# Moving low-part subtractions from VectorE to GpSimd in the tile loop of an attention and MLP kernel

## The edit

In the tile loop GpSimd makes the low parts of the odd g chunks and of x, which VectorE made before (that of the turned probabilities was on GpSimd already). Its order in a head becomes: low parts of v, of q, of the turned probabilities, of the even g, of k, of x (every second head), of the odd g. On VectorE the normalisation of the next head comes ahead of the odd rectifier. Up-products alternate between two PSUM banks from tile 1 on, so that each waits for the rectifier two chunks back. In tile 0 VectorE still makes the low parts, with that of x ahead of the transposes.

```diff
--- before.py
+++ after.py
@@ -312,7 +312,9 @@
 
         def up_bank(first_tile, j):
 
-            return acc[3] if first_tile and j == 0 else h_ps
+            if first_tile:
+                return h_ps if j else acc[3]
+            return pt_ps if j % 2 else h_ps
 
         def score_parts(b):
 
@@ -696,19 +698,27 @@
                 nc.gpsimd.tensor_tensor(v[:, :, 1, :], raw(u, c % 2)[:, V0:].rearrange("p (b d) -> p b d", b=BLOCKS),
                                         v[:, :, 0, :].bitcast(F32), ALU.subtract).then_inc(v_lo_done, 1)
 
-            def lo_kq(u, c):
-
+            def lo_q(u, c):
 
                 b, low = c % 2, slice(HEAD_DIM, P)
                 src = raw(u, b)
                 pool.wait_ge(kq_hi_done, kq_count(u))
                 nc.gpsimd.tensor_tensor(kq_hi[b][low, Q0:], src[low, Q0:V0], kq_hi[b][low, Q0:].bitcast(F32),
                                         ALU.subtract).then_inc(q_lo_done, 1)
-                pool.wait_ge(q_lo_done, kq_count(u))
+
+            def lo_k(u, c):
+
+                b = c % 2
+                src = raw(u, b)
                 if not isinstance(u, int) or u > KQ_FIRST:
                     pool.wait_ge(scores, u)
                 nc.gpsimd.tensor_tensor(k_lo, src[:, 0:Q0], kq_hi[b][:, 0:Q0].bitcast(F32),
                                         ALU.subtract).then_inc(k_lo_done, 1)
+
+            def lo_kq(u, c):
+                lo_q(u, c)
+                pool.wait_ge(q_lo_done, kq_count(u))
+                lo_k(u, c)
 
             def lo_unit(u, c):
                 lo_v(u, c)
@@ -764,17 +774,32 @@
                 nc.gpsimd.tensor_tensor(g_lo[:, j % 2], g_raw[:, :], g_hi[:, j % 2].bitcast(F32), ALU.subtract)\
                     .then_inc(g_lo_done, 1)
 
+            def lo_x(u, c, x_at):
+                pool.wait_ge(x_hi_done, u + 1)
+                m = bass.ds(x_at + (c // 2) * TOK, TOK)
+                nc.gpsimd.tensor_tensor(x_lo[:, m], x_raw[:, m], x_hi[:, m].bitcast(F32), ALU.subtract)\
+                    .then_inc(x_lo_done, 2)
+
             def tile(t, attention):
+                if isinstance(t, int):
+                    x_at = parity(t + 1) * KT * TOK
+                else:
+                    x_at = pool.snap(parity(t + 1) * (KT * TOK))
                 for c in range(HEADS):
                     u = (t + 1) * HEADS + c
                     more = attention == 2 or c < HEADS - 2
                     if more:
                         lo_v(u + 2, c + 2)
+                        pool.wait_ge(v_lo_done, pv_count(u + 2))
+                        lo_q(u + 2, c + 2)
+                        pool.wait_ge(q_lo_done, kq_count(u + 2))
                     lo_pt(u, c % 2)
                     lo_g(t, 2 * c)
                     if more:
-                        pool.wait_ge(g_lo_done, t * CH1 + 2 * c + 1)
-                        lo_kq(u + 2, c + 2)
+                        lo_k(u + 2, c + 2)
+                    if c % 2:
+                        lo_x(u, c, x_at)
+                    lo_g(t, 2 * c + 1)
 
             pool.wait_ge(w_lo_done, W1_UNITS)
             nc.gpsimd.memset(pt_turned[:, :, :], 0.0).then_inc(turned_cleared, 1)
@@ -905,7 +930,10 @@
 
                 n = t * CH1 + j
                 h = up_bank(first_tile, j)
-                if not first_tile or j >= 2:
+                if not first_tile:
+
+                    pe.wait_ge(g_done, n - 1)
+                elif j >= 2:
                     pe.wait_ge(g_done, n)
                 if first_tile:
                     pe.wait_ge(w_lo_done, 2 * j + 1)
@@ -1001,6 +1029,7 @@
             mix_early(PAIRS - 1, 0)
             mix_early(PAIRS - 1, 1)
             tile(0, 2)
+            pe.wait_ge(g_done, CH1)
             with pe.Fori(1, TILES - 2) as t:
                 tile(t, 2)
             tile(TILES - 2, 1)
@@ -1635,14 +1664,18 @@
                         empty_y(t - 1)
                     if attention:
                         sum_x(u, c, x_at)
-                    bend(t, 2 * c + 1, first)
+                    if first:
+                        bend(t, 2 * c + 1, first)
                     if more:
                         normalise(u + 1, (c + 1) % 2)
-                    lo_g(t, 2 * c + 1)
+                    if first:
+                        lo_g(t, 2 * c + 1)
+                        if c % 2:
+                            split_x_pair(u, c, x_at)
+                    else:
+                        bend(t, 2 * c + 1, first)
                     if more and u + 1 >= TURNED:
                         turn_probs(u + 1)
-                    if attention and c % 2:
-                        split_x_pair(u, c, x_at)
 
 
             nc.vector.memset(row_sum[:, :, :, 1], 1e-9)
```

## The computation

```python
def _attn_ref(q, k, v, mem_k, mem_v):           # 4 batches, 8 heads, 768 tokens, 64 wide
    for c in range(seq // 32):                  # chunks of 32 queries, 16 keys left, 8 right, 8 memory keys
        scores = scale * np.matmul(q_c, k_full.transpose(0, 1, 3, 2))
        a = np.exp(scores - np.max(scores, axis=-1, keepdims=True))
        a = a / (np.sum(a, axis=-1, keepdims=True) + 1e-09)
        out[:, :, c_start:c_end] = np.matmul(a, v_full)

def _moe_ref(x, w_in, w_out, alpha):            # 3072 x 512, inner width 2048
    h = x @ w_in
    g = np.maximum(h, 0.0) + alpha * np.minimum(h, 0.0)
    return g @ w_out

def _moe2_ref(x, w_a, w_b, w_out):              # inner width 1536
    return ((x @ w_a) * (x @ w_b)) @ w_out
```

## The kernel as it stood

| | before |
|---|---|
| median of 3 runs | 1162.72 us (1161.33 to 1163.44) |
| profiled execution | 1159.26 us, span 1157.5 us |
| PE busy | 1138.6 us, 98% |
| DVE busy | 901.5 us, 78% |
| ACT busy | 644.5 us, 56% |
| POOL busy | 354.4 us, 31%, all of it in the first half of the span |

### One profiled run, no edit

How to read it: one execution, slowest core, us unless ns; L and a number is a source line. 1 busy time by engine, 2 the same in 40 slices (tenths; PEclk the granted TensorE clock), 3 DMA queues, 4 the chain that set the end, 5 groups by cost and what they waited for, 6 DMA issues and landing times.

```text
span 1157.5 us, 18795 instructions
## 1 busy us (share of the span) xinstructions
PE 1138.6 (98%) x6006; PEld 1033.0 (89%) x6007; DVE 901.5 (78%) x2162; ACT 644.5 (56%) x1502; POOL 354.4 (31%) x333
## 2 busy tenths in 40 slices
PE   9999999999999999999999999999999999999998
PEld 7999999999999999999999888888888888888887
DVE  6888888887878888888744689899466898566675
ACT  7876655555655556656434555565445565444453
POOL 6996555554555545545135000000000000000000
PEclk9999999999999999999999999999999999999999
DMA  8353212112212121121201564667412157312054
GB/s 292 121 187 102 67 63 84 66 61 69 68 53 88 61 89 61 61 90 42 70 31 37 193 217 148 217 253 257 161 37 73 37 200 264 136 37 73 1 179 167
DMA packets 35800, 130.72 MB, mean 113 GB/s; under 512 B 3472, under 2 KB 7952, under 8 KB 33424
## 3 DMA queue, kind: packets, MB, share of 16 engines
q1 hardware_dynamic: 34528, 128.14, 32.5%
q10 hardware_dynamic: 1200, 1.70, 0.4%
HBM read 106.24 MB, written 23.59 MB: 112 GB/s over the span
## 4 chain that ended last, share of the span: by engine, by line
PE 92%; POOL 3%; DVE 2%; issue 1%; ACT 1%; DMA 0%; SPq 0%; POOLq 0%; DVEq 0%; ACTq 0%
PE bank L808 14%; PE bank L810 14%; PE bank L809 14%; PE bank L816 10%; PE bank L815 10%; PE bank L814 10%; PE pair_ps L816 5%; PE pair_ps L815 5%; PE pair_ps L814 5%; PE pair_ps L899 2%; PE pair_ps L828 2%; POOL w_first L720 1%; DVE pt_turned L1552 1%; POOL kq L710 0%; DMA y_stage<-w 0%
## 5 line engine op out<-in xcount | busy, mean ns | idle before, releaser
L1212 ACT ACTIVATE g_neg<-bank 128x384 f32<-128x384 f32 x128 | 62.8, 491 | 126.3 <-PE bank L810 125.8
L816 PE MATMUL bank<-yc,ws 128*128 128x512 f32 x324 | 126.0, 389 | 0.0
L815 PE MATMUL bank<-yc,ws 128*128 128x512 f32 x324 | 126.0, 389 | 0.0
L814 PE MATMUL bank<-yc,ws 128*128 128x512 f32 x324 | 126.0, 389 | 0.0
L1552 DVE STREAM_TRANSPOSE pt_turned<-prob 32x128 f32<-32x128 f32 x384 | 115.5, 301 | 4.6
L1596 DVE SCALAR_TENSOR_TENSOR g_raw<-g_neg,al,bank 128x384 f32<-128x384 f32 x128 | 78.5, 613 | 46.6 <-ACT g_neg L1212 42.4
L1182 ACT ACTIVATE prob<-prob,neg_max 96x128 f32<-96x128 f32 x220 | 85.7, 391 | 44.2 <-DVE neg_max L1526 43.9
L1390 ACT ACTIVATE p_split<-p_all 128x512 fp32r<-128x512 f32 x126 | 77.2, 630 | 53.2 <-PE bank L816 39.3
L808 PE MATMUL bank<-x_hi,w_first 128*128 (+1 forms) x256 | 87.9, 343 | 13.1 <-DVE x_lo L1580 12.8
L1820 DVE TENSOR_TENSOR p_split<-p_all,p_split 128x512 fp32r<-128x512 f32 x126 | 84.9, 684 | 12.9 <-ACT p_split L1390 12.5
L1220 ACT ACTIVATE g_hi<-g_raw 128x384 fp32r<-128x384 f32 x128 | 67.3, 526 | 49.5 <-DVE g_raw L1596 45.4
(11 more groups left out here) (196 smaller groups left out, 3210.8 us busy)
## 6 DMA issues: line engine op xcount, KB each, us to landing
wo_parts<-wo_dram SPq DMA_DIRECT2D x42, 768.0 KB, 4.7
u_raw<-units SPq DMA_DIRECT2D x53, 576.0 KB, 3.7
wr<-w_ab SPq DMA_DIRECT2D x18, 1024.0 KB, 5.0
wo_dram<-wo_stage SPq DMA_DIRECT2D x14, 768.0 KB, 8.5
y_dram<-y_stage SPq DMA_DIRECT2D x6, 768.0 KB, 4.4
out<-o_stage SPq DMA_DIRECT2D x9, 512.0 KB, 4.8
y_stage<-w SPq DMA_DIRECT2D x16, 256.0 KB, 3.0
wr<-y_dram SPq DMA_DIRECT2D x8, 512.0 KB, 5.5
```

Source lines behind the costliest of these rows:

```text
L814: nc.tensor.matmul(out_ap, w_hi, m_hi, start=first, stop=False, skip_group_check=True)
L815: nc.tensor.matmul(out_ap, w_hi, m_lo, start=False, stop=False, skip_group_check=True)
L816: return nc.tensor.matmul(out_ap, w_lo, m_hi, start=False, stop=True, skip_group_check=True)
```

## Measured

New time over old: 0.9768, so faster.

The kernel after the change takes 1134.68 us (4 runs, 1133.65 to 1135.27) against 1162.03 us for the kernel before (4 runs, 1158.42 to 1163.44): a ratio of 0.9768, with a 95% interval from 0.9744 to 0.9792, or 27 us less. The forecast was 1145 us with a range from 1140 to 1153 us. The profiled execution took 1134.74 us with a span of 1132.9 us, where before it was 1157.5 us.

A forecast was written before the change was run, and what follows sets the result against it. TensorE, busy for 98% of the span, was taken as the bound. 1162.7 less 12.8 (waits for x_lo) less 4.9 (half clock) plus 1 (stray waits) gave 1146, taken as 1145 us, range 1140 to 1153 us.

The forecast's parts named there:

- The wait for x_lo: At tile starts: TensorE waits for x_lo of the last head pair, 12.8 us in 6 waits, and all of it should go.
- The half clock: Behind three of the six waits: stretches at granted clock 0.83 to 0.85, 4.9 us in all, most of it expected back.
- The late mix: In the tile loop: TensorE waits only for x_lo, repeating every 9.27 us per head; VectorE's saving of 0.55 us entered no sum.
- stray waits: Anywhere in the changed kernel: 1 us added to the sum, since the new chains fit only thinly.
- more clock dips: Timed runs before lie 3.5 us above the profiled one and may hold more dips, so 1145 us instead of 1146.
- the start of the sum: The time of the kernel before, from which the forecast subtracted its gains: 1162.7 us.
- The thin margins on GpSimd: Odd g_lo ends 0.4 us before the down-product loads; the turned probabilities' low part ends near 224.5, next mix near 224.9.
- Contention, the strongest way to the other side: GpSimd's operations stretched, g_lo or turned low part 0.4 us late in 48 heads: 19 us added, 1165 us; slower 0.07.
- The second bank: Up-products in the tile loop: with the other bank they no longer wait for the late rectifier; no separate gain stated.

## Looking back

### Why the prediction was right in kind and too small

**The main cause.** The kernel is bound by TensorE, and all of the gain is time in which TensorE stood or ran slowly in the loop over tiles. Three losses went, and runs that remove one after the other give each its size. With matmuls of constants in the wait for x_lo, which keep the wait and remove the half clock, the time fell from 1159.84 to 1153.85 us: 6.0 us for the clock. With x_lo ahead of the transposes on VectorE and nothing else changed it was 1142.23 us: 11.6 us more, for the wait at six tile starts. The whole change took 1134.68 us: 7.5 us more, for a mix of the values that came 0.31 us late in every second head, since it may not overwrite the scores until VectorE has taken the maximum from them. That was 24 mixes in the run with x_lo moved alone; after the change one is left, early in the loop, and the traces differ by 7.0 us. In the kernel before 18 mixes were late; at a tile's start the wait for x_lo hid the fourth.

**The wait for x_lo: right.** The prediction said that GpSimd would end x_lo about 1.3 us before TensorE asks for it, 3.9 us behind the start of the mix, and that all 12.8 us would go. In the trace after x_lo ends 3.9 us behind it, TensorE had run out of other work 5.0 us behind it in the trace before, and no such wait is left. The runs give 11.6 us for it.

**The half clock: right.** The prediction took 4.9 us from three stretches at a granted clock of 0.83 to 0.85, the lower level (1.2 GHz) for a part of each. With the wait filled with matmuls, so that TensorE was not idle, the clock stayed at 1.00 and the kernel took 6.0 us less (4.3 to 8.1 us by the interval), the wait being as long as ever. The 4.9 us lie in that interval.

**The late mix: missing from the sum.** This is the step that failed: the prediction said that the wait for x_lo is the only thing that TensorE waits for in the loop, and so gave no price to the 0.55 us per head that it saw VectorE save. The list of waits for PE named nothing else there, but the list for the weight loads did: 5.3 us in 15 waits for the maximum, with 1.2 us more in 3 that the profile puts down to issue. It could also be read from the head period: the prediction took 9.27 us from one head and did not look at the next, which took 9.57 us. VectorE had 0.15 us to spare between the maximum and the mix in one head, and x_lo took 0.48 us from the next. With x_lo moved within VectorE's program and all work left on VectorE, 24 mixes were late, and the kernel took 7.5 us more than after the change.

**The distance of 10.3 us.** The late mixes are 7.5 us of it. The clock was 1.1 us more than the sum had and the wait 1.2 us less, so these cancel. The 1 us allowed for stray waits did not come, and the prediction had taken 1 us off its sum for more clock dips; these cancel too. The remaining 2.9 us are the start of the sum: it began from 1162.7 us, and the 13 later runs of the kernel before have 1159.84 us as their median. Which of the two the change should be set against is not settled by these runs.

**The thin margins on GpSimd: right.** The turned probabilities' low part was forecast to end 0.4 us before the mix. It ends at 218.64 us and the mix loads at 219.09 us. The odd g_lo was forecast with 0.4 us to spare. In the head that ends a pair GpSimd does it from 214.57 for 1.02 us and the down-product loads at 216.01 us, 0.42 us later; in the next head the margin is 0.55 us. No wait of TensorE is put down to them in the loop.

**Contention, the strongest way to the other side: real, but in another place.** The prediction feared that GpSimd's operations would be stretched. In the loop they were not, beyond 0.02 to 0.22 us of x_lo. It is VectorE that can suffer: with x_lo on GpSimd and the rest as before, the normalisation started 0.12 us behind it, took 1.44 us instead of 0.69 us, and the kernel took 1148.3 us. With x_lo held until the normalisation was over it took 1136.09 us. The trace before had shown this already, in tile 0, where GpSimd also splits the weights:

```profile
91.84 1.29 POOL L710 TENSOR_TENSOR kq<-u_raw,kq 128x512 fp32r<-128x512 f32 x1
...
92.07 1.61 DVE L1542 TENSOR_TENSOR prob<-prob,inv_sum 96x512 f32<-96x512 f32 x1
```

In the loop of before none of the 116 operations of VectorE with two SBUF inputs that make x_lo, g_lo or the normalised probabilities overlapped one of GpSimd, so its loop times held no sign of it. The change escapes this because the normalisation stands ahead of the odd rectifier. In the trace after:

```profile
212.60 0.69 DVE L1571 TENSOR_TENSOR prob<-prob,inv_sum 96x512 f32<-96x512 f32 x1
...
213.02 1.13 POOL L780 TENSOR_TENSOR x_lo<-x_raw,x_hi  x1 [1.55 <-ACT x_hi L1227]
```

Here VectorE starts first and keeps its 0.69 us, and GpSimd's x_lo takes 1.13 us, which costs nothing. The Trainium skill, page "SBUF — State Buffer", section "Who interferes with whom", says that a VectorE instruction with two SBUF inputs contends with a GpSimd instruction that reads SBUF, that the shared ports are an exclusive lock, and that the order of issue decides who blocks. Both traces agree as to who is slowed, but for the near tie told below. A full block of the later start would give the normalisation 0.90 us of waiting in the run with 1.44 us (215.86 to GpSimd's end at 216.76) and 0.69 us of work, 1.59 us in all, near what was measured. In the trace after it would move x_lo's end to 0.27 + 1.02 us behind its start, 1.29 us, where it took 1.13 us. Both are 0.15 to 0.16 us short of a full block by the recorded ends. That difference is constant, and so the traces bear the block out: in all 22 slowed normalisations the end comes 0.54 to 0.55 us behind GpSimd's end, whether they began 0.02 or 0.22 us behind it, and in the trace after all 23 x_lo end 0.87 to 0.88 us behind the normalisation's. The later one waits for the first and does not share with it. In the one case where both started within 0.01 us, VectorE kept its time, and x_lo took 2.04 us: it ended 0.88 us behind the g_lo that VectorE made next.

**The second bank: needed by the new order.** The prediction said that the up-product no longer waits for the late rectifier. With one bank in the changed kernel the time was 1157.64 us, 23 us more. The bank is no gain by itself; it pays for putting the normalisation ahead of the odd rectifier. With the old order and one bank, x_lo on GpSimd and held until the normalisation was over, the kernel took 1136.09 us, and its waits stood at tile starts, for x_lo. So the old order had hardly anything to gain from a second bank, though that pair was not run.

**What each part is worth.** With x_lo back on VectorE ahead of the transposes and the rest of the change kept, the kernel took 1135.03 us. So the move of x_lo to GpSimd is not needed once the odd g_lo is there. With x_lo there and the odd g_lo on VectorE, the 1136.09 us above, the late mixes were gone too. What they want is about half a microsecond less on VectorE ahead of the maximum, from either operation. Two rivals were not run: the odd g_lo on GpSimd with the old order of VectorE, and the new order with two banks and nothing more on GpSimd.

### What to carry to other kernels

When one engine bounds the kernel, measure the period of its repeated step over several repeats and read the waits of its weight loads too: delays of 0.3 us hardly show under matmuls whose recorded ends overlap the next start. Before work is moved to GpSimd, see whether moving it within VectorE's program is enough, and where it must move, let VectorE's operations with two SBUF operands start first. Parts of a change that look separate (an order, a bank) can be what makes another part free.

### What the runs showed of the hardware that was not expected

Who starts first decides who pays. With x_lo on GpSimd and the rest as before, VectorE's normalisation, a tensor_tensor with both operands in SBUF, took 1.34 to 1.55 us instead of 0.69 us in the 22 cases in which GpSimd's tensor_tensor had started first. After the change it overlapped GpSimd's in 23 cases, had started first in all of them, and took 0.69 us. The rectifier, which reads one operand from PSUM, took 0.60 to 0.62 us in all of the loop, with GpSimd at work beside it or not (223.03 us before, against GpSimd's operation from 223.16 us).

Idle stretches of TensorE of no more than 2.2 us by the list of waits were enough to be followed by 3.4 us at the lower clock in three of six cases in the profile before, and in none when matmuls filled them.
